# Placing the attention visit behind the second product, with other unit pairs, weight steps and gap queues

## The edit

The attention visit of a step follows the second product on TensorE, where it stood between the first and the second. ScalarE no longer waits for the masked scores before it copies the item's output, and does so after its arctan and sine work. Where the sines of an even unit and of the next odd unit were computed together in the odd step, those of an odd unit and of the next even unit are now computed together in the even step; VectorE likewise finishes both in the even step, with the item's work between them, and the low part of x first. The blocks of W1_STEPS are taken in odd steps, two or three each, and the queue of SyncE issues weight loads after the step's chunk and gap transfers. Of six gap transfers three are issued by SyncE and three by ScalarE.

```diff
--- before.py
+++ after.py
@@ -38,8 +38,8 @@
 IN, OUT = 0, 1
 
 W1_FIRST = [(IN, 0), (IN, 1), (IN, 2), (IN, 3), (OUT, 0)]
-W1_STEPS = {0: [(OUT, 1)], 1: [(IN, 4)], 2: [(OUT, 2), (IN, 5)], 3: [(OUT, 3), (IN, 6)], 4: [(OUT, 4), (IN, 7)],
-            5: [(OUT, 5)], 6: [(OUT, 6)], 7: [(OUT, 7)]}
+W1_STEPS = {1: [(OUT, 1), (IN, 4), (IN, 5)], 3: [(OUT, 2), (OUT, 3), (IN, 6)], 5: [(OUT, 4), (IN, 7), (OUT, 5)],
+            7: [(OUT, 6), (OUT, 7)]}
 W1_ORDER = W1_FIRST + [x for _v in sorted(W1_STEPS) for x in W1_STEPS[_v]]
 
 W2_STEPS = {}
@@ -297,16 +297,16 @@
                 load_weights(j)
             next_w = [len(W1_FIRST) + W_BUFS]
             for V in range(2 * ALL):
-                for j in range(next_w[0], len(HI_STEP)):
-                    if HI_STEP[j - W_BUFS] + 1 <= V:
-                        load_weights(j)
-                        next_w[0] += 1
                 n = main_at(V)
                 if n is not None:
                     if n + 2 < N_ITEMS:
                         load_chunk(n + 2)
                     if n % 2:
-                        fill_gaps(sp, n // PER, n % PER // 2)
+                        fill_gaps(sp, n // PER, n % PER // 2, heads=(0,))
+                for j in range(next_w[0], len(HI_STEP)):
+                    if HI_STEP[j - W_BUFS] <= V:
+                        load_weights(j)
+                        next_w[0] += 1
                 if V == ALL - UNITS:
                     load_x2(0)
                     load_x2(1)
@@ -759,10 +759,9 @@
             for V in range(2 * ALL + LAG):
                 if 2 <= V < 2 * ALL:
                     first_product(V)
-                if V >= 2:
-                    attention_after(V)
                 if V >= LAG:
                     second_product(V - LAG)
+                    attention_after(V)
 
         @block.scalar
         def _(act):
@@ -800,9 +799,17 @@
             def attention_after(V):
                 n = main_at(V)
                 if n is not None:
-                    if n + 1 < N_ITEMS:
-                        act.wait_ge(scores_done, n + 2)
                     split_x_hi(n)
+                    if n % 2:
+                        fill_gaps(act, n // PER, n % PER // 2, heads=(1,))
+
+            def arctan(V):
+                act.wait_ge(sig_done, V + 1)
+                act.activation(T[V % 2], T[V % 2], ACT.Arctan).then_inc(atan_done, 1)
+
+            def sine(V):
+                act.wait_ge(atan_done, V + 1)
+                act.activation(T[V % 2], T[V % 2], ACT.Sin, scale=2.0).then_inc(sin_done, 1)
 
             def drain_y(G):
                 layer, g = divmod(G, GROUPS)
@@ -848,18 +855,15 @@
                         act.wait_ge(g_split, V - 1)
                     act.activation(T[i], h_bank(V)[:, 0:2, :], ACT.Sigmoid, bias=neg_ln2[:, :]).then_inc(sig_done, 1)
                     act.activation(h_sb[i], h_bank(V)[:, 0:2, :], ACT.Copy).then_inc(h_free, 1)
+                    if i and V < ALL - 1:
+                        arctan(V)
+                    else:
+                        if 0 < V < ALL - 1:
+                            sine(V - 1)
+                        arctan(V)
+                        sine(V)
+                        act.preload_act_table(ACT.Sigmoid if V + 1 < ALL else ACT.Exp)
                     attention_after(V)
-                    if i == 0:
-                        act.wait_ge(sig_done, V + 1)
-                        act.activation(T[0], T[0], ACT.Arctan).then_inc(atan_done, 1)
-                    else:
-                        act.wait_ge(atan_done, V)
-                        act.activation(T[0], T[0], ACT.Sin, scale=2.0).then_inc(sin_done, 1)
-                        act.wait_ge(sig_done, V + 1)
-                        act.activation(T[1], T[1], ACT.Arctan).then_inc(atan_done, 1)
-                        act.wait_ge(atan_done, V + 1)
-                        act.activation(T[1], T[1], ACT.Sin, scale=2.0).then_inc(sin_done, 1)
-                        act.preload_act_table(ACT.Sigmoid if V + 1 < ALL else ACT.Exp)
                 elif V < 2 * ALL:
                     act.wait_ge(h_done, V + 1)
                     act.wait_ge(g_split, V - 1)
@@ -991,11 +995,11 @@
             def attention_after(V):
                 n = main_at(V)
                 if n is not None:
+                    split_x_lo(n)
                     if n + 1 < N_ITEMS:
                         mask_scores(n + 1)
                     if n < N_KV:
                         update_state(n)
-                    split_x_lo(n)
 
             decay_T(0)
             dve.wait_ge(masks, MASKS)
@@ -1028,17 +1032,19 @@
             next_w = [len(W1_FIRST)]
             own_scores(PER + 1)
             for V in range(2 * ALL):
-                if V % 2 == 0 and 1 <= V <= ALL:
-                    mish(V - 1)
-                attention_after(V)
-                for _ in W1_STEPS.get(V - 1, []):
-                    weight_lo(next_w[0])
-                    next_w[0] += 1
-                if V % 2 and V <= ALL:
-                    mish(V - 1)
+                if V % 2 and V < ALL:
                     n = main_at(V + 1)
                     if n is not None and n + 1 < N_ITEMS:
                         own_scores(n + 1)
+                    for _ in W1_STEPS.get(V, []):
+                        weight_lo(next_w[0])
+                        next_w[0] += 1
+                elif V <= ALL:
+                    if V > 0:
+                        mish(V - 1)
+                    attention_after(V)
+                    if V < ALL:
+                        mish(V)
                 if V >= ALL:
                     elu(V)
                 g = x2_group_at(V)
```

## What the kernel has to compute

```python
# r, k, v: (4, 8, 768, 48); w, u: (8, 48); both layers: 3072 tokens, 384 -> 2048 -> 384
for t in range(S):
    kt, vt, rt = (k[:, :, t], v[:, :, t], r[:, :, t])
    cur = np.einsum('bhd,bhe->bhde', u[None] * kt, vt)
    y[:, :, t] = np.einsum('bhd,bhde->bhe', rt, state + cur)
    state = w[None, :, :, None] * state + np.einsum('bhd,bhe->bhde', kt, vt)
x = y.transpose(0, 2, 1, 3).reshape(B * S, H * D)
h = x @ w_in                                    # layer 1
sp = np.where(h > 20.0, h, np.log1p(np.exp(np.minimum(h, 20.0))))
x = (h * np.tanh(sp)) @ w_out
h = x @ w_in2                                   # layer 2
out = np.where(h > 0.0, h, np.exp(np.minimum(h, 0.0)) - 1.0) @ w_out2
```

## Where the time went without the edit

| what | value |
|---|---|
| time, median of 3 runs | 887.45 us (887.26 to 888.16) |
| the profiled execution's own time | 889.26 us |
| its span | 887.7 us |
| granted TensorE clock, mean | 0.988 of full speed |
| TensorE matmul (PE) busy | 863.1 us, 97% |
| VectorE (DVE) busy | 473.3 us, 53% |
| ScalarE (ACT) busy | 372.8 us, 42% |
| GpSimd (POOL) busy | 165.9 us, 19% |

### Profiler output for the unedited kernel

The page is one execution under the profiler, slowest core; times in us unless marked ns, Lnnn a source line. Parts: engine busy times, 40 slices in busy tenths (PEclk is TensorE's granted clock), DMA queues, the critical chain, the costliest instruction groups (busy, mean ns, idle before and its releaser), DMA issues.

```text
span 887.7 us, 14643 instructions
## 1 busy us (share of the span) xinstructions
PE 863.1 (97%) x6480; PEld 713.1 (80%) x6480; DVE 473.3 (53%) x520; ACT 372.8 (42%) x372; POOL 165.9 (19%) x123
## 2 busy tenths in 40 slices
PE   6889989999999999999999999999999999999998
PEld 4768768888888888888788888888888888888886
DVE  6786654555444554444445954554454454455443
ACT  2276747666566755666778421121121211211211
POOL 7633334222332223200033500000000000000000
PEclk9899989999999999999999999999999999999999
DMA  7434333113211222202123310010010000000000
GB/s 266 158 122 141 141 111 105 52 62 110 88 61 52 96 69 95 96 2 81 53 65 115 107 34 3 35 37 1 36 36 1 36 1 0 36 1 1 36 0 36
DMA packets 19489, 57.19 MB, mean 64 GB/s; under 512 B 2912, under 2 KB 5344, under 8 KB 19424
## 3 DMA queue, kind: packets, MB, share of 16 engines
q1 hardware_dynamic: 15696, 46.41, 15.5%
q10 hardware_dynamic: 3728, 9.83, 3.2%
HBM read 44.44 MB, written 9.44 MB: 61 GB/s over the span
## 4 chain that ended last, share of the span: by engine, by line
PE 93%; ACT 2%; DVE 2%; issue 1%; DMA 1%; POOL 1%; SPq 0%; DVEq 0%; ACTq 0%
PE y_ps L720 44%; PE h_ps L668 32%; PE a_ps L668 11%; PE a_ps L553 2%; PE a_ps L543 1%; PE a_ps L530 1%; DMA att<-in_att 1%; PE y_ps L561 1%; PE y_ps L668 0%; ACT L857 0%; ACT mid L849 0%; ACT mid L857 0%; DVE mid L234 0%; POOL att L361 0%; DVE g_lo L973 0%
## 5 line engine op out<-in xcount | busy, mean ns | idle before, releaser
L668 PE MATMUL h_ps<-x_split,win_hi 128*128 128x512 f32 (+1 forms) x864 | 266.9, 391 | 4.2 <-issue 4.2
L720 PE MATMUL y_ps<-g_hi,wout_hi 128*128 128x512 f32 x576 | 227.1, 394 | 2.5 <-ACT mid L825 2.0
L720 PE MATMUL y_ps<-g_lo,wout_hi 128*128 128x512 f32 x576 | 224.8, 390 | 0.0
L720 PE MATMUL y_ps<-g_hi,wout_lo 128*128 128x512 f32 x576 | 224.8, 390 | 0.0
L668 PEld LDWEIGHTS h_ps<-x_split,win_hi 128*128 128x128 f32 x864 | 163.7, 191 | 38.1 <-issue 4.9
L668 PE MATMUL h_ps<-x_split,win_lo 128*128 128x512 f32 (+1 forms) x432 | 168.5, 390 | 0.0
L980 DVE TENSOR_TENSOR mid<-mid 128x1024 f32<-128x1024 f32 x48 | 61.5, 1281 | 191.9 <-ACT mid L857 191.9
L720 PEld LDWEIGHTS y_ps<-g_hi,wout_hi 128*128 128x128 f32 x576 | 108.4, 188 | 26.2 <-issue 2.4
L720 PEld LDWEIGHTS y_ps<-g_hi,wout_lo 128*128 128x128 f32 x576 | 108.5, 188 | 23.0
L973 DVE TENSOR_TENSOR g_lo<-mid,g_hi 128x1024 fp32r<-128x1024 f32 x96 | 125.0, 1302 | 3.3
L720 PEld LDWEIGHTS y_ps<-g_lo,wout_hi 128*128 128x128 f32 x576 | 108.6, 188 | 21.9
(11 more groups left out here) (117 smaller groups left out, 801.4 us busy)
## 6 DMA issues: line engine op xcount, KB each, us to landing
att<-in_att SPq DMA_DIRECT2D x22, 584.0 KB, 6.2
att<-in_att SPq DMA_DIRECT2D x22, 512.0 KB, 4.3
w_raw<-in_w_in SPq DMA_DIRECT2D x16, 384.0 KB, 3.7
w_raw<-in_w_out SPq DMA_DIRECT2D x16, 384.0 KB, 3.1
x_dram<-mid ACTq DMA_DIRECT2D x6, 768.0 KB, 4.1
att<-x_dram SPq DMA_DIRECT2D x6, 768.0 KB, 4.3
out<-mid ACTq DMA_DIRECT2D x5, 768.0 KB, 3.8
x_split<-x_split SPq DMA_DIRECT2D x66, 32.0 KB, 2.1
```

Of the source, the lines that this page charges most:

```text
L668: m = nc.tensor.matmul(ps, a, b_, start=n == 0, stop=n == len(terms) - 1)
L720: m = nc.tensor.matmul(y_ps[:, o, :], a, b_, start=unit == 0 and t == 0 and j == 0, stop=unit == UNITS - 1 and t == 1 and j == 2, skip_gro ...
```

## On the chip

The edit hardly moved the run time (-0.44%).

The changed kernel took 884.69 us (median of 11 runs; 883.28 to 886.25), beside 888.16 us for 11 runs of the kernel before on the same chip. The medians differ by 3.5 us. The ratio is 0.9956, 95% interval 0.9945 to 0.9968: 0.44% faster, which would be 3.9 us. The profiled execution after has a span of 883.2 us against 887.7 us.

A forecast was written before the change was run, and what follows sets the result against it. TensorE was taken to bound the kernel, so gains come only where it stands still, mostly in the first 130 us. Terms summed to -7.2, with +0.7 for small waits: 887.45 - 6.5 = 881 us, range 876 to 888.

The forecast's parts named there:

- The start: First second product, now before attention item 5: TensorE waits some 5 us unfilled, 2.3 us of attention follow; +1.5 us.
- the weight blocks: Weight blocks that come earlier in the kernel were estimated to save time: -1.2 us.
- the largest term: Before unit 8's first product: gap transfers issued faster and ahead of weights, -3.5 us, and -2.0 us of clock.
- in half of 3.77 us: Before unit 8's first product: gap transfers go out in half their issue time; part of -3.5 and -2.0 us.
- ahead of the weights: Before unit 8's first product: gap transfers go out before weight loads; part of -3.5 and -2.0 us.
- The drained bank: Late in the first layer: an odd ScalarE step without sines or table load drains some 4 us earlier; -2.0 us.
- operand at 57.5 us: First second product: its operand is ready at 57.5 us at the earliest, counting ScalarE's work, against 58.58 before.
- other small waits: New small waits, no place named, were expected to cost +0.7 us.
- The reverse that was feared: All five group boundaries: gap transfers or freed banks 2 to 3 us late, 12 us lost, 893 us; slower overall 0.13.

## Looking back

### Why the prediction was nearly right, and which term was mis-sized

The prediction said 881 us, 6.5 us faster, with a range of 876 to 888 us; the kernel took 884.69 us beside 888.16 us, inside the range and 0.44% faster (ratio 0.9956, interval 0.9945 to 0.9968), about half of the gain. It had the direction and most of the places of gain and loss right. The start and the weight blocks were mis-sized, and one of its two reasons for the largest term had no effect.

**Main cause of the gain: weight loads no longer stand ahead of the chunk and gap transfers in SyncE's queue.** In the kernel before, a weight load of step 6 waited for its buffer until 107.01 us, and everything behind it in that engine's program waited too: the chunk load, free to go at about 99 us, went at 107.39 us, and the six gap transfers (small copies that complete the next group's x) at 108.39 us right behind it. SyncE's queue in the kernel before:

```profile
107.01 0.33 SPq L269 DMA_DIRECT2D w_raw<-in_w_in  x1
107.39 0.43 SPq L251 DMA_DIRECT2D att<-in_att  x1
```

TensorE then stood still for 4.16 us before the first product of the next group, and the granted clock was at half (1.2 GHz) from about 114 to 121 us. The kernel before with nothing changed but this order took 881.60 us beside 888.19 (ratio 0.9919, interval 0.9893 to 0.9944). So this part alone is worth 6.6 us, more than the whole change kept; its trace has neither the wait nor the half clock. The changed kernel with the weight loads ahead again was not run. The prediction had "-3.5 and -2.0 of clock" for the boundary; the trace of the changed kernel shows -4.16 for the wait and about -2.1 for the slow stretch after it.

**The queue split has no share in it.** The prediction named two reasons for the gain at the boundary, that gap transfers go "in half of 3.77 us" and that they go "ahead of the weights", and did not part them. The first has no effect on the time. That the term came out near its size is luck in this respect: the right reason stood beside it. With two queues and the old order the kernel took 887.76 us against 888.19 (ratio 0.9994, 0.9974 to 1.0013); the changed kernel with all six on one queue kept its ratio to before (0.9957 against 0.9956). The deadline was missed because the transfers were issued late, not because six issues take long: with the new order six issues over 3.77 us were in time. The Trainium skill, "DMA: Bandwidth & Descriptors", section "Issuing engines are not separate DMA queues", says that starting DMAs from several engines only saves the time to start them; these two runs agree. In the changed kernel that saving of 1.9 us lay where nothing waited for it. In the old order it took the wait at the boundary from 4.16 to 1.6 us, but a wait before it grew from 1.19 to 2.2 us, and the time did not change.

**The drained bank: as predicted, by the trace.** The prediction took -2.0 us because the odd step loses its sines. The drain began at 438.01 us before and at 430.46 us in the changed kernel, now itself waiting 0.37 us for TensorE, and TensorE's wait of 1.96 us is gone. This part was not run alone. With only the queue order changed the wait of 2.0 us was still there, and that kernel took 881.60 us; the whole change with its start mended, as told below, took 879.43 us. The difference of 2.2 us fits this term, though the runs of the two kernels overlap.

**The start: right in sign, +1.5 us said, +2.6 to +4.0 us measured. This is the larger of the terms that were mis-sized.** From the end of the product of unit 2 to the start of that of unit 3 TensorE took 12.10 us before and 16.06 us after, 3.96 us more. The product of unit 2 ended 1.38 us sooner in the profiled execution after, and the product of unit 3 began 2.58 us later. The prediction expected an idle stretch of 5 us, because the attention visit now stands behind the second product (the product with w_out) and nothing fills the time, and it counted no slow clock for it. Idle were 7.01 us, where the kernel before had 3.81 us in three waits. The second product behind it, at half clock, took 6.9 us where it took 5.9 us before and 4.3 us at full clock. The trace of the changed kernel shows why the wait was long, VectorE first:

```profile
49.71 0.69 DVE L951 TENSOR_TENSOR x_split<-a_ps,x_split 128x512 fp32r<-128x512 f32 x1 [4.97 <-ACT x_split L797]
...
51.52 1.12 DVE L963 TENSOR_TENSOR state<-state,w_power 128x384 f32<-128x384 f32 x1
52.57 2.01 DVE L984 TENSOR_TENSOR mid<-mid 128x1024 f32<-128x1024 f32 x1
54.62 1.37 DVE L975 CAST g_hi<-mid 128x1024 fp32r<-128x1024 f32 x1
56.02 1.90 DVE L977 TENSOR_TENSOR g_lo<-mid,g_hi 128x1024 fp32r<-128x1024 f32 x1
```

```profile
46.70 1.06 ACT L812 ACTIVATE mid<-mid 128x1024 f32<-128x1024 f32 x1
47.78 1.28 ACT L865 ACT_TABLE_LOAD   x1
49.08 0.60 ACT L797 ACTIVATE x_split<-a_ps 128x512 fp32r<-128x512 f32 x1
```

The sine of unit 0 was done at 47.76 us, but VectorE's program has the visit's work first, and that begins only when ScalarE, after the sine and a table load, has copied the attention output. VectorE idles 4.97 us, works on the visit, and begins unit 0 at 52.57 us, then beside GpSimd: 5.4 us for three instructions that took 3.2 us where they ran ahead of GpSimd's work. So TensorE waited 7.01 us and the clock was at half until past 62 us (windows of the changed kernel, with the granted clock as the third number from the end):

```profile
60.00:62.00 2.00, 2.00 (x7) 1.52 (x6) 1.73 (x2) 1.97 (x3) 0.00 (x0) 0.50 0.49 103
62.00:64.00 2.00, 2.00 (x7) 1.60 (x6) 1.53 (x2) 1.97 (x3) 0.00 (x0) 0.60 0.97 356
```

That VectorE's order sets this wait, and not the place of the visit on TensorE, was shown twice. With unit 0 ahead of the visit's work on VectorE, in step 0 alone, the wait was 0.85 us and the kernel took 879.43 us, 5.3 us less. With the visit put back ahead of the second product, the first second product still began at 57.73 us and the kernel took 883.78 us. What the place decides is whether the wait is filled: in that run the product of unit 3 began at 64.02 us instead of 67.02, but later waits took most of that back. The prediction's operand at 57.5 us "at the earliest" was near the 57.97 us measured; it named ScalarE's work for it and said nothing of VectorE's order, which one swap in step 0 shows to be the cause, so the time came out near with the cause unnamed. A faster ScalarE did not help: in two other runs with the changed order on VectorE (the visit put back ahead; all six gap transfers on one queue) ScalarE began unit 0 at 40.86 and 41.03 us instead of 42.42, and VectorE still began it only at 52.30 and 52.18 us instead of 52.57, behind a state update that took 2.42 and 2.13 us beside GpSimd instead of 1.12.

**Weight blocks: -1.2 us said, nothing kept.** This term was mis-sized too. The wait of 1.19 us near 98 us went, but it also went when only the queue order was changed, so earlier weight blocks were not needed for it. In its place two waits of 1.2 us in all appeared for blocks that VectorE now splits up to three at a time, behind other work. With the start mended they grew to 3.3 us. With the 0.9 us of other small waits, where +0.7 was said, this part of the sum came to about +0.9 us instead of -0.5. The new weight steps were not run alone.

**The reverse that was feared did not come.** The prediction's strongest way to 893 us was that gap transfers, or the banks in which TensorE leaves h for ScalarE, come 2 to 3 us late at every boundary between groups. The changed kernel shows 0.4 us for the former, once, and 0.5 us for the latter, once; one queue in place of two added nothing. Where the visit stood ahead of the second product and the rest was as changed, the h bank was late eight times, 3.1 us in all. That the later visit gives ScalarE the room in which it copies h is a reading of these waits and was not tested further.

So: order of the queue about -6.6 us (a run of its own, in which the wait near 98 us is contained), drained bank -2.0 us, start +4.0 us and new weight and small waits +2.1 us (from traces). That comes to a gain of 2.5 us beside 3.5 us between the medians; with +2.6 us for the start it would be 3.9 us.

### What to carry to other kernels

An engine's program is a queue: a load that waits for a free buffer holds back every transfer behind it, so put what can go now ahead of what must wait, and do that before spreading transfers over more queues. When the order of two pieces of work is swapped on one engine, ask at the first iterations, where nothing fills the gaps, which piece the busiest engine wants first on each of the helpers; the settled steps here had room and showed nothing of the 7 us wait at the start. A gain of some microseconds can be the remainder of a larger gain and a loss that is easily undone, and parts run alone show that.

### What the runs showed of the hardware

VectorE's instructions take longer beside GpSimd's. From 140 to 400 us, groups by line in the kernel before and then in the changed one (count, busy us, mean ns of one, idle before):

```profile
L980 DVE TENSOR_TENSOR mid<-mid 128x1024 f32<-128x1024 f32 x28 | 34.1, 1217 | 123.8 <-ACT mid L857 123.8
L971 DVE CAST g_hi<-mid 128x1024 fp32r<-128x1024 f32 x28 | 19.4, 694 | 1.0
L959 DVE TENSOR_TENSOR state<-state,w_power 128x384 f32<-128x384 f32 x13 | 7.3, 558 | 0.4
```

```profile
L984 DVE TENSOR_TENSOR mid<-mid 128x1024 f32<-128x1024 f32 x28 | 43.0, 1535 | 57.7 <-ACT mid L812 57.7
L975 DVE CAST g_hi<-mid 128x1024 fp32r<-128x1024 f32 x28 | 32.7, 1169 | 1.0
L963 DVE TENSOR_TENSOR state<-state,w_power 128x384 f32<-128x384 f32 x13 | 24.6, 1896 | 0.4
```

The same instructions are longer, and one that took 558 ns on average (the state update) takes 1896 ns. A single pair of the changed kernel, VectorE and GpSimd at one time:

```profile
299.73 2.81 DVE L975 CAST g_hi<-mid 128x1024 fp32r<-128x1024 f32 x1
```

```profile
298.75 3.23 POOL L234 TENSOR_TENSOR att<-att,pow_kr 128x1024 f32<-128x1024 f32 x1 [12.59 <-DMA att<-in_att]
```

The cast, 0.69 us when alone, ended 2.81 us after its start, at 302.54 us, 0.56 us after GpSimd's multiply had ended at 301.98. In the kernel before, GpSimd's multiply stood from 298.51 to 300.92 us while VectorE was idle (its next instruction began at 305.88 us, after 8.85 us of idle time):

```profile
298.51 2.41 POOL L234 TENSOR_TENSOR att<-att,pow_kr 128x1024 f32<-128x1024 f32 x1 [15.09 <-DMA att<-in_att]
```

The Trainium skill, "SBUF — State Buffer", section "Who interferes with whom", says that a VectorE instruction with two inputs in SBUF, or a copy or cast that uses both ports, contends with GpSimd's reads for a shared port pair which one of them holds for a whole instruction; these rows agree. GpSimd's multiply, which starts when the chunk has landed, began at nearly the same time in both (298.51 and 298.75 us); what moved onto it is VectorE's work on the units, of which one now follows the visit's work in the even step. VectorE's busy time rose by 57 us. Most of that goes with the new order and not with the later visit on TensorE: with only the visit put back ahead of the second product VectorE was busy for 520.3 us, where the changed kernel has 530.6 and the kernel before 473.3 us. In settled steps TensorE shows no wait for it. At the start unit 0 took 5.4 us on VectorE where it took 3.2 us ahead of GpSimd's work, but it took 5.0 us beside GpSimd in the kernel before as well, so this is a part of the wait of 7.01 us and hardly of what the change added.
